# One block for the common steps and the last batch's experts, another order of loads, and the mixing of chunk 0 in other slots

### What is the reference?

```python
# attention: q_l, k_l, v_l (4, 8, 512, 64); q_g, k_g, v_g (4, 8, 32, 64)
out_g = sm(scale * q_g @ k_all.T) @ v_all                # k_all, v_all: global, then local
s_ll = where(abs(pos[:, None] - pos[None, :]) <= 32, scale * q_l @ k_l.T, -1e9)
out_l = sm(concat([scale * q_l @ k_g.T, s_ll])) @ v_all
x = concat([out_g, out_l])                               # (4, 544, 512)
# experts: the two best of four for each token
topk, w = two best of x @ w_gate, softmax over the two
for e in range(4):
    a = sm(causal(scale * (x @ wq[e]) @ (x @ wk[e]).T))
    out += mask_e * w_e * (a @ (x @ wv[e]) @ wo[e])
# channel mixing: x_prev is x shifted by one token within a batch
xk, xr = mu_k * x + (1 - mu_k) * x_prev, mu_r * x + (1 - mu_r) * x_prev
result = sigmoid(xr @ w_r) * (relu(xk @ w_k) ** 2 @ w_v)
```

### Which lines change?

The functions for the common steps and for the last batch's experts become one, with one block, so that each engine goes on from the last common step to the first slot of the last batch without a block's end between. The buffers of the second part are allocated where the attention's buffers were, and the loads of the mixing factors and of the channel mixing's weights are issued behind the last attention load, once all keys and queries are turned. In each batch's loads the second half's global tokens come right behind the first half's; in batch 1, pair 6 comes ahead of the experts' value and output weights. In the last common step VectorE splits x (XL) ahead of `norm` and `invert`. The mixing of chunk 0 is in slots 2 and 3 of the last batch (before: 5 and 7), its high parts in 5 and 6 (6 and 8), its low parts in 7 and 8 (7 and 9). Group 2 of the hidden layer of chunk 0 is made in this block, half ahead of the output products and half behind them, and not in the third block.

```diff
     for b in range(1, B):
         load_global(b, 0)
+        load_global(b, 1)
         load_pair(4 * b)
         load_pair(4 * b + 1)
         if b == 1:
             load_v(b, 0)
             load_projection(0)
             load_projection(1)
             copy_v(sp, a, b, 0)
+            load_pair(4 * b + 2)
             load_values_and_outputs()
-            load_pair(4 * b + 2)
         else:
             load_pair(4 * b + 2)
             load_v(b, 0)
             copy_v(sp, a, b, 0)
-        load_global(b, 1)
         load_pair(4 * b + 3)
         load_v(b, 1)
         copy_v(sp, a, b, 1)
...
-    MIX_AT, HIGH_AT, LOW_AT = (5, 7), (6, 8), (7, 9)
-    EARLY = (9, 10)
+    MIX_AT, HIGH_AT, LOW_AT, EARLY = (2, 3), (5, 6), (7, 8), (9, 10)
...
         @block.sync
         def _(sp):
+            attention_sync(nc, sp, keep, a, e, ins)
+            sp.wait_ge(a.k_turned, 4 * B)
+            sp.wait_ge(a.q_turned, 4 * B)
+            with nc.allow_non_contiguous_dma(reason="512 mixing factors, one per partition and chunk"):
+                sp.dma_start(keep.mu[:, 0, :], mu_k.rearrange("(c p) -> p c", p=P)).then_inc(mu_loaded, 16)
+                sp.dma_start(keep.mu[:, 1, :], mu_r.rearrange("(c p) -> p c", p=P)).then_inc(mu_loaded, 16)
             for n, (src, hi, lo) in enumerate(pieces):
                 if n >= NRAW:
                     sp.wait_ge(w_lo, n - NRAW + 1)
                 sp.dma_start(raw[:, n % NRAW, :], src).then_inc(raw_loaded[n % NRAW], 16)
-                if n == NRAW - 1:
...
         @block.tensor
...
             hidden(nc, keep, 1, 1, FIRST)
             ex.weigh(B, 1)
+            hidden(nc, keep, 2, 0, FIRST)
             for n in range(8):
                 ex.output(B, n)
-                if n == 1:
-                    pe.wait_ge(w_lo, len(pieces))
+            hidden(nc, keep, 2, 1, FIRST)
+            pe.wait_ge(w_lo, len(pieces))
...
         @block.vector
...
                 ex.maxima(b, s)
+                if t == last_step:
+                    at.split_lo(t)
                 at.norm(t)
...
                 ex.keep_probs(b, s)
-                at.split_lo(t)
+                if t != last_step:
+                    at.split_lo(t)
...
                 if s in MIX_AT:
                     if s == MIX_AT[0]:
                         dve.wait_ge(mu_loaded, 32)
-                        dve.wait_ge(e.o_kept, 8)
                     mix(nc, dve, keep, 0, MIX_AT.index(s), FIRST, keep.mixed_first)
...
 def channel_mix_phase(nc, keep, e, out):
...
-                    for g in range(0 if c else 2, FC // 2):
-                        if c or g >= 2:
+                    for g in range(0 if c else 3, FC // 2):
+                        if c or g >= 3:
                             pe.wait_ge(relued, 4 * c + g - 1)
```

More of the change, by code:

```diff
@@ L1367, in mix, with attention_and_experts @@
     last.then_inc(done, 1)
-def last_experts(nc, keep, e, mu_k, mu_r, w_k, w_r, w_v):
-    a, last = keep.attention, B - 1
+def attention_and_experts(nc, keep, a, e, ins, mu_k, mu_r, w_k, w_r, w_v):
+    last, last_step = B - 1, STEPS - 1
     pieces = [(w_k[P * c:P * c + P, n:n + 512], keep.w_kH[:, c, n:n + 512], keep.w_kL[:, c, n:n + 512])
@@ L1375, in last_experts @@
     pieces += [(w_r[P * c:P * c + P, :], keep.WRH[:, c, :], keep.WRL[:, c, :]) for c in range(DC)]
-    NRAW = 4
+    raw, NRAW = keep.raw_b, 4
     mix_hi = [keep.XH[:, :, FIRST * n:FIRST * n + FIRST] for n in range(2)]
     mix_lo = [keep.XL[:, :, FIRST * n:FIRST * n + FIRST] for n in range(2)]
-    MIX_AT, HIGH_AT, LOW_AT = (5, 7), (6, 8), (7, 9)
-    EARLY = (9, 10)
[L1382 to L1395, removed]
-                    if n == NRAW - 1:
[L1397 to L1424, removed]
-                    if n == 1:
-                        pe.wait_ge(w_lo, len(pieces))
[L1428 to L1435, removed]
-                    nc.scalar.activation(mix_hi[n], keep.mixed[:, n, :, :], ACT.Copy).then_inc(keep.mix_hi, 1)
-                for s in range(SLOTS):
-                    ex.exps(last, s)
-                    ex.keep_first(last, s)
-                    ex.y_high(last, s)
-                    ex.keep_second(last, s)
-                    ex.keep_probs(last, s)
-                    if s in HIGH_AT:
-                        mix_high(HIGH_AT.index(s))
-                    act.wait_ge(raw_loaded[s % NRAW], 16 * (s // NRAW + 1))
-                    nc.scalar.activation(pieces[s][1], raw[:, s % NRAW, :], ACT.Copy).then_inc(w_hi, 1)
-                ex.keep_probs(B, 0)
-                ex.y_high(B, 2)
-                for n in range(8):
-                    ex.keep_output(B, n)
-            @block.vector
-            def _(dve):
-                ex = experts_vector(nc, dve, keep, a, e)
-                def mix_low(n):
-                    dve.wait_ge(keep.mix_hi, n + 1)
-                    nc.vector.tensor_tensor(mix_lo[n], keep.mixed[:, n, :, :], mix_hi[n], ALU.subtract).then_inc(keep.mix_lo, 1)
-                for s in range(SLOTS):
-                    ex.gate_ranks(last, s)
-                    ex.maxima(last, s)
-                    ex.gate_shares(last, s)
-                    ex.keep_keys(last, s, 0)
-                    ex.y_low(last, s)
-                    ex.invert(last, s)
-                    ex.keep_keys(last, s, 1)
-                    ex.keep_probs(last, s)
-                    if s in MIX_AT:
-                        if s == MIX_AT[0]:
-                            dve.wait_ge(mu_loaded, 32)
-                            dve.wait_ge(e.o_kept, 8)
-                        mix(nc, dve, keep, 0, MIX_AT.index(s), FIRST, keep.mixed_first)
-                    if s in LOW_AT:
-                        mix_low(LOW_AT.index(s))
-                ex.keep_probs(B, 0)
-                ex.y_low(B, 2)
-            @block.gpsimd
-            def _(pool):
-                ex = experts_pool(nc, pool, keep, e)
-                for s in range(SLOTS):
-                    ex.scale(last, s)
-                    src, hi, lo = pieces[s]
-                    pool.wait_ge(w_hi, s + 1)
-                    nc.gpsimd.tensor_tensor(lo, raw[:, s % NRAW, :], hi, ALU.subtract).then_inc(w_lo, 1)
@@ new lines, in attention_and_experts, with _, mix_high, mix_low @@
+    MIX_AT, HIGH_AT, LOW_AT, EARLY = (2, 3), (5, 6), (7, 8), (9, 10)
+    raw_loaded = [keep.mem.sem(f"b_raw_loaded{i}") for i in range(NRAW)]
+    w_hi, w_lo, mu_loaded = keep.mem.sem("b_w_hi"), keep.mem.sem("b_w_lo"), keep.mem.sem("mu_loaded")
+    with nc.Block() as block:
+        @block.sync
+        def _(sp):
+            attention_sync(nc, sp, keep, a, e, ins)
[4 more added lines that the diff above has]
+                sp.dma_start(keep.mu[:, 1, :], mu_r.rearrange("(c p) -> p c", p=P)).then_inc(mu_loaded, 16)
+            for n, (src, hi, lo) in enumerate(pieces):
+                if n >= NRAW:
+                    sp.wait_ge(w_lo, n - NRAW + 1)
+                sp.dma_start(raw[:, n % NRAW, :], src).then_inc(raw_loaded[n % NRAW], 16)
+            for f in range(8):
+                sp.dma_start(keep.raw_v[:, f, :], w_v[P * f:P * f + P, :]).then_inc(keep.v_raw_loaded[f], 16)
+        @block.gpsimd
+        def _(pool):
+            at, ex = attention_pool(nc, pool, keep, a, e), experts_pool(nc, pool, keep, e)
+            at.keys_global(-1)
+            at.keys_global(0)
+            copy_v(pool, a, 0, 0)
+            ex.set_up()
+            for t in range(STEPS):
+                if t:
+                    at.keys_global(t)
+                if t == 4:
+                    copy_v(pool, a, 0, 1)
+                if shared(t):
+                    ex.scale(*slot_of(t))
+                at.split_weights(t)
+            for s in range(SLOTS):
+                ex.scale(last, s)
+                src, hi, lo = pieces[s]
+                pool.wait_ge(w_hi, s + 1)
+                nc.gpsimd.tensor_tensor(lo, raw[:, s % NRAW, :], hi, ALU.subtract).then_inc(w_lo, 1)
+        @block.tensor
+        def _(pe):
+            at, ex = attention_tensor(nc, pe, keep, a, e), experts_tensor(nc, pe, keep, a, e)
+            keep.banks = at
+            pe.wait_ge(a.pool_set, IDENTITIES)
+            pe.wait_ge(a.dve_set, 1)
+            at.turn(-1)
+            pe.wait_ge(a.dve_set, 3)
+            for t in range(STEPS):
+                at.turn_probs(t)
+                if not shared(t):
+                    at.weigh(t)
+                    at.scores(t)
+                    at.turn(t)
+                    at.turn_back(t)
+                    continue
+                b, s = slot_of(t)
+                ex.scores(b, s)
+                at.weigh(t)
+                ex.first(b, s)
+                at.turn(t)
+                ex.weigh(b, s)
+                at.scores(t)
+                at.turn_back(t)
+                ex.second(b, s)
+                ex.turn_probs(b, s, t)
+            for s in range(SLOTS):
+                ex.scores(last, s)
+                ex.first(last, s)
+                ex.weigh(last, s)
```

(120 more changed lines are left out.)

### What did one profiled run look like?

The page is one execution under the profiler, slowest core; times in us unless marked ns, Lnnn a source line. Parts: engine busy times, 40 slices in busy tenths (PEclk is TensorE's granted clock), DMA queues, the critical chain, the costliest instruction groups (busy, mean ns, idle before and its releaser), DMA issues. The chain is left out here.

```text
span 630.0 us, 15122 instructions
## 1 busy us (share of the span) xinstructions
PE 569.9 (90%) x6100; PEld 475.1 (75%) x6100; DVE 321.6 (51%) x791; ACT 275.5 (44%) x721; POOL 105.4 (17%) x184
## 2 busy tenths in 40 slices
PE   4785799887999979999598898999999999999997
PEld 3564588555886858877496677798988989898986
DVE  4476335757366574564327543863735445363411
ACT  2477445665457573574335545522314131330401
POOL 4203221223003121032225461200000000000000
PEclk9699699999999999999799889999999999999999
DMA  6979653316124050000212310000000000000000
GB/s 156 181 174 228 149 116 91 68 34 159 35 54 105 6 118 2 3 2 2 68 34 69 95 72 1 1 35 17 18 34 1 34 0 34 18 18 33 1 34 17
DMA packets 75429, 36.53 MB, mean 58 GB/s; under 512 B 68320, under 2 KB 68320, under 8 KB 75360
## 3 DMA queue, kind: packets, MB, share of 16 engines
q1 hardware_dynamic: 74656, 33.23, 21.5%
q0 software_dynamic: 704, 2.33, 1.5%
HBM read 21.77 MB, written 4.46 MB: 42 GB/s over the span
## 5 line engine op out<-in xcount | busy, mean ns | idle before, releaser
L1588 ACT ACTIVATE square<-bank_S 128x512 f32<-128x512 f32 (+1 forms) x35 | 20.0, 573 | 140.9 <-PE bank_S L41 138.9
L39 PE MATMUL bank_S<-XH,w_kL 128*128 128x256 f32 (+1 forms) x280 | 78.7, 281 | 2.3 <-ACT square L1588 1.4
L40 PE MATMUL bank_S<-XL,w_kH 128*128 128x256 f32 (+1 forms) x280 | 78.4, 280 | 0.0
L41 PE MATMUL bank_S<-XH,w_kH 128*128 128x256 f32 (+1 forms) x280 | 78.4, 280 | 0.0
L39 PEld LDWEIGHTS bank_S<-XH,w_kL 128*128 128x128 f32 x280 | 52.9, 189 | 3.1 <-ACT square L1588 1.6
L39 PE MATMUL bank_W<-w_vH,HL 128*128 128x512 f32 x136 | 53.2, 391 | 0.7 <-DVE HL L1637 0.7
L40 PEld LDWEIGHTS bank_S<-XL,w_kH 128*128 128x128 f32 x280 | 52.9, 189 | 0.4
L40 PE MATMUL bank_W<-w_vL,HH 128*128 128x512 f32 x136 | 53.0, 390 | 0.0
L41 PE MATMUL bank_W<-w_vH,HH 128*128 128x512 f32 x136 | 53.0, 390 | 0.0
L41 PEld LDWEIGHTS bank_S<-XH,w_kH 128*128 128x128 f32 x280 | 52.9, 189 | 0.0
L1647 DVE TENSOR_TENSOR square<-square 128x512 f32<-128x512 f32 (+1 forms) x36 | 24.7, 689 | 42.5 <-ACT square L1588 42.3
(11 more groups left out here) (250 smaller groups left out, 1451.8 us busy)
## 6 DMA issues: line engine op xcount, KB each, us to landing
out_dram<-gate SPq DMA_DIRECT2D x17, 256.0 KB, 2.0
QKn<-in_k_l_dram SPq DMA_DIRECT2D x32, 128.0 KB, 2.9
QKn<-in_q_l_dram SPq DMA_DIRECT2D x32, 128.0 KB, 3.0
VW<-in_v_l_dram SPq DMA_DIRECT2D x40, 96.0 KB, 2.2
VW<-VW SPq DMA_DIRECT2D x18, 130.0 KB, 3.6
raw_b<-in_moe_w_k_dram SPq DMA_DIRECT2D x8, 256.0 KB, 2.8
raw_v_c<-in_moe_w_v_dram SPq DMA_DIRECT2D x8, 256.0 KB, 5.0
VW<-VW SPq DMA_DIRECT2D x6, 325.0 KB, 3.6
```

Of the source, the lines that this page charges most:

```text
L39: nc.tensor.matmul(out, al, bh, start=(starts and k == 0), stop=False)
L40: nc.tensor.matmul(out, ah, bl, start=False, stop=False)
L41: last = nc.tensor.matmul(out, ah, bh, start=False, stop=(ends and k == n - 1))
L1588: nc.scalar.activation(square[:, g % 2, 0:2 * n], made, ACT.Relu).then_inc(relued, 1)
```

### How long did it take before?

| | |
|---|---|
| time, median of 3 runs | 630.64 us (628.83 to 631.39) |
| the profiled execution's own time | 631.75 us |
| its span | 630.0 us |
| mean granted TensorE clock | 0.965 |
| TensorE matmul busy | 569.9 us (90%) |
| VectorE busy | 321.6 us (51%) |
| ScalarE busy | 275.5 us (44%) |
| GpSimd busy | 105.4 us (17%) |

### Faster or slower?

The kernel now needs 2.7% less time.

The changed kernel takes 613.39 us (median of 4 runs, 611.91 to 615.32) and the kernel before 631.01 us (628.83 to 632.5): a ratio of 0.9729, 95% interval 0.9694 to 0.9763, or 17.6 us less. The forecast was 620 us, 614 to 626. The direction was right, the gain was larger than forecast, and the median lies 0.6 us under the range.

The account below looks back on a forecast made before the run. The prediction took TensorE to bound the kernel, more through chains with the other engines than by its own work. Its terms, -3.8 - 2 - 3 - 2.5 + 0.7 = -10.6 us, gave 620 us, between 614 and 626.

Parts of the forecast that it names:

- The end of the common steps: Before the last batch's projections: one block and an earlier split of x save about 3.8 us, the clock about 2 us more.
- The mixing: Last batch, slots 5 and 7: it delays the maxima; in slots 2 and 3 VectorE has more room, 2.5 us gained.
- What was feared: Last batch: the mixing in slot 3, which also holds the gate, stalls slot 4; part of the slower ending, 634 us.
- The loads: Global tokens loaded earlier: the Gn wait at 65.03 us goes, but copies and weights come later; 3 us of 5.7 gained.
- Group 2 of the hidden layer: First half fills the 1.42 us wait for YL; second half delays the next block by about 0.7 us, a loss.
- The strongest way to end slower: Copies and weights stall first shared steps beyond Gn's gain, slot 4 stalls, a stop before last products lowers clock: 634 us.

### Why the direction was right and the gain too small

The measured outcome, 17.6 us less (ratio 0.9729), has three causes of similar size. The largest in time is the move of the mixing of chunk 0 to slots 2 and 3 of the last batch, with its high and low parts behind it. Done alone in the kernel before, it gave 7.0 us (623.94 against 630.98); undone alone in the changed kernel, it lengthened the stretch from slot 4 to the hidden layer's group 1 from 36.74 to 46.33 us and brought the time back to 624.34 us (ratio 0.9849). The end of a block between the common steps and the last batch is the second, with 5.6 us in the trace when it alone was put back. The order of the loads is the third, with 5.4 us (ratio 0.9914) when it was done alone. Against these stand 0.95 us, and 1.6 us more where the clock fell, for group 2 of the hidden layer. Later chunks each took 0.17 us less. With the profile's own steps the sum closes by construction (6.4 + 6.1 + 8.3 - 2.3 + 1.1 = 19.6 us of span); with the loads and the mixing as timed alone and the rest from the traces it is 5.4 + 5.6 + 7.0, less 1.0 to 2.5, plus 1.1, so 16.6 to 18.1 us, which holds the 17.6. The two timed terms are each known to some 1.9 us only, so that this sum fits so closely is in part luck.

Point by point:

- **The end of the common steps, forecast 3.8 + 2 = 5.8 us: right.** The forecast took the stop and the slow work behind it as two terms. It gave 6.1 us, 4.3 of idle time and 1.8 of slower work, and the mechanism was the forecast one. TensorE's stop fell from 5.5 to 1.2 us, and its work, at a granted clock of 0.50 behind the stop before, ran at 1.00. One thing was put in the wrong place: the forecast gave part of it to the earlier split of x, but with the split early and the block's end back, TensorE still stood 4.67 us, until 1.5 us after GpSimd had ended too. The split alone is worth 0.5 us.

- **The mixing, forecast 2.5 us: the step that failed.** The forecast said that the mixing delays VectorE's maxima, and TensorE with them. That mechanism was right (the mixing, in slots 5 and 7, stands ahead of the maxima of slots 6 and 8), but the term was mis-sized: it measured 7.0 us in time and 8.3 us in the trace. The forecast showed no working for its 2.5 us, which is less than the idle time alone in the two windows of 5 us that it quoted (1.50 + 1.62 = 3.12 us); over the whole stretch the idle time went down by 3.8 us. The lower clock (0.78 in one of these windows, 0.89 over the whole stretch of 45 us) was named but not priced, although the same stop-and-slow pattern was priced at the block's end. In this trace it cost more than the stops: TensorE was busy for 39.86 us before and 35.33 us after with the same matmuls, 4.5 us; in two other executions with the old slots it was 3.2 and 5.8 us. What was feared, that slot 3 with the gate would pay for it, is 0.7 us: slot 4 to the first output product takes 5.07 us after and 4.39 before.

- **The loads, forecast 3 of 5.7 us: mis-sized.** The forecast set the wait for the global tokens (Gn) against later copies and weights. The Gn wait of 5.74 us went and a wait of 3.69 us for the experts' weights came, much as forecast, a difference of 2 us. But 5.4 us (3.5 to 7.3) were gained in time with the order of the loads changed alone, and 2.7 us at batch 1's keys in that kernel's trace. Where the rest comes from stays open. The clock over 60 to 80 us was 0.66 before and 0.91 in the changed kernel, but 0.83 with the loads alone and also with the mixing alone, where the old order had a Gn wait of 5.96 us; so it does not go by the loads only. The first 160 us vary by up to 5 us between executions with the new order, so this size rests on the timed run.

- **Group 2 of the hidden layer, forecast 0.7 us lost: right in kind, low in size.** The wait of 1.42 us for YL (the low part of the experts' result) was filled as forecast, and 2.3 us more of wait came ahead of the last products, 0.95 us lost in all. The clock can add to it: the 3.0 us wait that now stands ahead of the last products was followed by a clock of 0.62 over 3 us in the changed kernel, and by 1.00 in two others.

- **The strongest way to end slower** (later copies and weights stall the first shared steps for more than Gn's wait gave, slot 4 stalls, the clock falls ahead of the last products; 634 us): all three came, but at 3.7 us (less than Gn's 5.7), 0.7 and 1.6 us.

The Trainium skill, in "TensorE: Matmul & The Clock Gate", section "HAM oscillation — how this bites in real kernels", describes a kernel in which waits make the clock fall and each piece of work after them starts slow. This case's trace agrees: the block's end alone, put back, gives a stop of 4.67 us and then a clock of 0.50. Part 1 of that page, on a kernel's slow start, calls the penalty run-variable, and adds that it is under 1% of a typical span. The first agrees, with 29.4 or 27.8 us behind the same 3.0 us wait. The second is no reason to leave the clock out of a sum here: the 4.5 us of one stretch are 0.7% of the span of 630 us, yet more than half of the 8.3 us gained there, and TensorE's busy time fell by 9.6 us, 1.5% of the span, in all.

The mixing is also shorter in its new place, which no forecast term had. Timelines of the kernel before (slot 5) and of the changed kernel (slot 2), the four multiply-adds on VectorE and the GpSimd work near them:

```profile
339.54 2.27 POOL L1234 TENSOR_SCALAR scratch<-scratch,rinv_m,coef 128x384 f32<-128x384 f32 x2
...
341.31 2.99 DVE L1358 SCALAR_TENSOR_TENSOR mixed<-step,mu,xP 128x256 f32<-128x256 f32 x4
...
341.78 1.45 POOL L1487 TENSOR_TENSOR w_kL<-raw_b,w_kH 128x512 fp32r<-128x512 f32 x1
```

```profile
314.00 1.67 DVE L1250 SCALAR_TENSOR_TENSOR mixed<-step,mu,xP 128x256 f32<-128x256 f32 x4
...
316.54 1.29 POOL L1311 TENSOR_TENSOR w_kL<-raw_b,w_kH 128x512 fp32r<-128x512 f32 x1 [8.70 <-ACT w_kH L1403]
```

Beside GpSimd's work the four take 2.99 us, with GpSimd idle 1.67 us. In slot 3 the other four take 1.65 us with GpSimd at work, and there it is GpSimd that is slow: its two scalings of 128x128 take 1.74 us (from 321.33 us), against 0.88 us in slot 8 of the kernel before (from 360.49 us). The Trainium skill's "SBUF — State Buffer", section "SBUF: two separate sides", says that the two engines share a port pair as a lock, held for a whole instruction; these lengths agree with it, as one of the two engines is slow where they meet, though no run here moved GpSimd's work by itself.

Left open: the 0.17 us in each later chunk (27.87 and 27.69 us). It is in every run made from the changed kernel, also with two blocks and with group 2 back, and in neither run made from the kernel before. The memory's layout is common to those runs, but it wasn't tried by itself.

### What carries over to other kernels?

Work that an engine off the critical path does between two links of a chain delays the chain: here TensorE stood 2.5 and 1.6 us behind the mixing. The same work three and four slots earlier, where that engine had room, cost 0.7 us. Price a stop of TensorE as two terms, the idle time and the slower matmuls behind it, and read the second from the window that follows the stop (busy time of the same number of matmuls, granted clock); it need not come in every execution. At the end of a block TensorE went on 1.5 us after GpSimd, the last engine, had ended, so look at what ends last on each engine and not only at the operand that TensorE needs.

### What did the runs show that was not expected?

The same order of work at the kernel's start takes different times: with the new loads, batch 1's keys start at 156.14, 156.24, 159.88, 159.96 or 161.23 us in five executions, with the old order at 160.57 and 162.64, and with the global tokens alone put back at 162.12. In the three slower ones of the five the granted clock was 0.91 from 120 to 140 us, and 1.00 in the other two. After a wait of 3.0 us at the same place in the program the clock fell in two of four executions, for 1.6 us. A change at the start should be judged by several timed runs, not by the difference of two traces.
